# A three-layer kernel: the first layer's up product by Strassen's scheme, weight factors formed once a block, sums on GpSimd

### What is the reference?

```python
def _attn_ref(q, k, v, g_norm):                 # 4 x 8 heads, 576 tokens, 64 each
    kv = np.einsum('bhsd,bhse->bhde', k, v)
    out = np.einsum('bhsd,bhde->bhse', q, kv)
    rms = np.sqrt(np.mean(out * out, axis=-1, keepdims=True) + 1e-06)
    return out / rms * g_norm

def _moe_ref(x, w_in, w_out):                   # x 2304 x 512, w_in 512 x 2048, w_out 2048 x 512
    h = x @ w_in
    sp = np.where(h > 20.0, h, np.log1p(np.exp(np.minimum(h, 20.0))))
    g = h * np.tanh(sp)                         # mish
    return g @ w_out

def _moe2_ref(x, w_in, w_out, g_ln):            # w_in 512 x 1024, w_out 1024 x 512
    h = x @ w_in
    e = np.exp(h - np.max(h, axis=-1, keepdims=True))
    sm = e / (np.sum(e, axis=-1, keepdims=True) + 1e-09)
    solu = h * sm
    mu, var = solu.mean(-1, keepdims=True), solu.var(-1, keepdims=True)
    return ((solu - mu) / np.sqrt(var + 1e-06) * g_ln) @ w_out

# reference: _moe2_ref(_moe_ref(_attn_ref(...) as 2304 x 512))
```

### What was edited?

The step is now a pair of hidden chunks, `p` and `p + 8`. The up product of a pair is a 2 x 2 block product: the model width in two halves, the two hidden chunks, and the block's tokens in two halves. Seven products of half the tokens replace eight. The factors of the weights are no longer kept for the whole kernel: `w_in` is loaded anew in every block, a pair at a time (`raw`), and its seven factors are formed on the way, with four sums on GpSimd. The factors of the tokens are formed once a block, also with four sums on GpSimd. ScalarE and VectorE take the seven products out of PSUM and add them up before mish. The first two tile pairs of the second layer have their token sums on GpSimd as well. The core of the diff:

```diff
+ORDER1 = [Q5, Q1, Q2, Q3, Q6, Q7, Q4]
+ORDER0 = [Q5, Q1, Q3, Q6, Q7, Q2, Q4]
+WEIGHTS_AT = [0, 5, 1, 4, 3, 6, 2]
+PIECE_OF = {Q1: 0, Q2: 1, Q3: 1, Q5: 2, Q7: 2, Q6: 3, Q4: 3}
...
+            def load_raw(s):
+                if s >= 2:
+                    sp.wait_ge(wl_done, s - 1)
+                p = s % NP1
+                sp.dma_start(raw[s % 2].rearrange("p a b -> p (a b)"), w_in[:, p * UNIT:(p + 1) * UNIT]
+                             ).then_inc(raw_in[s % 2], 16)
...
+            def block_sums(i):
+                t0, n = BLOCKS[i]
+                h, done = n // 2, 4 * i
+                b11, b12 = X[:, 0:2, t0:t0 + h], X[:, 0:2, t0 + h:t0 + n]
+                b21, b22 = X[:, 2:4, t0:t0 + h], X[:, 2:4, t0 + h:t0 + n]
+                pool.wait_ge(att_x, KC if i == 0 else NT)
+                if i >= 1:
+                    pool.wait_ge(xs_lo_done, 4 * i)
+                nc.gpsimd.tensor_tensor(xt[:, 0:2, 0:h], b11, b12, ALU.subtract).then_inc(x_sums, 1)
+                nc.gpsimd.tensor_tensor(xt[:, 0:2, h:n], b12, b22, ALU.subtract).then_inc(x_sums, 1)
+                pool.wait_ge(x_sums, done + 2)
+                nc.gpsimd.tensor_tensor(xt[:, 2:4, h:n], xt[:, 0:2, h:n], b11, ALU.subtract).then_inc(x_sums, 1)
+                pool.wait_ge(x_sums, done + 3)
+                nc.gpsimd.tensor_tensor(xt[:, 2:4, 0:h], xt[:, 2:4, h:n], b21, ALU.add).then_inc(x_sums, 1)
+            def factor_sums(s):
+                r, done = raw[s % 2], 4 * s
+                pool.wait_ge(wl_first, s + 1)
+                nc.gpsimd.tensor_tensor(r[:, 2, :], r[:, 3, :], r[:, 2, :], ALU.add).then_inc(w_sums, 1)
+                pool.wait_ge(w_sums, done + 1)
+                nc.gpsimd.tensor_tensor(r[:, 3, :], r[:, 0, :], r[:, 3, :], ALU.add).then_inc(w_sums, 1)
+                pool.wait_ge(w_sums, done + 2)
+                nc.gpsimd.tensor_tensor(r[:, 0, :], r[:, 2, :], r[:, 0, :], ALU.add).then_inc(w_sums, 1)
+                pool.wait_ge(w_sums, done + 3)
+                nc.gpsimd.tensor_tensor(r[:, 1, :], r[:, 1, :], r[:, 0, :], ALU.add).then_inc(w_sums, 1)
...
+            factor_sums(0)
+            block_sums(0)
+            for s in range(1, NS):
+                factor_sums(s)
+                if s % NP1 == NP1 - 3 and s // NP1 + 1 < NB:
+                    block_sums(s // NP1 + 1)
+            pair_sums(0)
+            pair_sums(1)
...
+            def up(s, q):
+                i, p = divmod(s, NP1)
+                h, r = BLOCKS[i][1] // 2, s % 2
...
+                        pe.wait_ge(att_x, NT)
+                elif q == Q5:
+                    pe.wait_ge(u12_done, s)
+                elif q == Q1:
+                    pe.wait_ge(uv_kept, s)
+                elif q == Q7:
+                    pe.wait_ge(ur_done, s)
+                elif q == Q2:
+                    pe.wait_ge(u21_done, s)
+                if q == Q5:
+                    pe.wait_ge(wl_done, s + 1)
+                elif q == Q3:
+                    pe.wait_ge(u5_kept, s + 1)
+                elif q == Q6:
+                    pe.wait_ge(u1_kept, s + 1)
+                elif q == Q4:
+                    pe.wait_ge(u11_done, s + 1)
+                if p == 0:
+                    pe.wait_ge(xs_lo_done, 4 * i + PIECE_OF[q] + 1)
+                dst = bank[:, BANK_OF[q], 0:h]
+                at, cols = {Q1: (0, 0), Q2: (1, 0), Q3: (1, h), Q5: (3, 0), Q7: (3, h), Q4: (5, 0), Q6: (5, h)}[q]
+                for c in range(2):
+                    w_hi, w_lo = wr_hi[r][:, WEIGHTS_AT[q], c, :], wr_lo[r][:, WEIGHTS_AT[q], c, :]
+                    row, col = (0, c * h) if q == Q1 else (at + c, cols)
+                    x_hi, x_lo = xs_hi[:, row, col:col + h], xs_lo[:, row, col:col + h]
+                    f, l = c == 0 and not ONTO[q], c == 1 and q not in (Q1, Q5)
+                    nc.tensor.matmul(dst, w_hi, x_hi, start=f, stop=False, skip_group_check=True)
+                    nc.tensor.matmul(dst, w_hi, x_lo, start=False, stop=False, skip_group_check=True)
+                    last = nc.tensor.matmul(dst, w_lo, x_hi, start=False, stop=l, skip_group_check=True)
+                last.then_inc(u_done, 1)
...
-            up(1, (0, 1))
             turn_x(NT - 1)
-            up(1, (2, 3))
-            for s in range(2, NS):
-                down(s - 2)
-                up(s)
-            pe.wait_ge(stage_used, 2 * U1)
-            down(NS - 2)
+            up(0, Q7)
+            up(0, Q2)
+            up(0, Q4)
+            for s in range(1, NS):
+                for q in ORDER1:
+                    up(s, q)
+                down(s - 1)
...
+            def keep_u5(s):
+                h, n = BLOCKS[s // NP1][1] // 2, BLOCKS[s // NP1][1]
+                act.wait_ge(u_done, after(s, Q5))
                 if s >= 2:
                     act.wait_ge(glo_done, s - 1)
-                nc.scalar.activation(gb[s % 2][:, 0:n], h_ps[s % 4][:, 0:n], ACT.Mish).then_inc(g_done, 1)
+                nc.scalar.activation(hc[s % 2][:, 1, h:n], bank[:, BANK_OF[Q5], 0:h], ACT.Copy).then_inc(u5_kept, 1)
...
+            def keep_uv(s):
+                h = BLOCKS[s // NP1][1] // 2
+                act.wait_ge(u_done, after(s, Q6))
+                if s >= 1:
+                    act.wait_ge(ur_done, s)
+                nc.scalar.activation(v2[:, 0:h], bank[:, BANK_OF[Q6], 0:h], ACT.Copy).then_inc(uv_kept, 1)
+            def gate(s):
+                n = BLOCKS[s // NP1][1]
+                act.wait_ge(u11_done, s + 1)
+                act.wait_ge(u12_done, s + 1)
+                nc.scalar.activation(hc[s % 2][:, 0, 0:n], hc[s % 2][:, 0, 0:n], ACT.Mish).then_inc(mish_done, 1)
+                act.wait_ge(u21_done, s + 1)
+                nc.scalar.activation(hc[s % 2][:, 1, 0:n], hc[s % 2][:, 1, 0:n], ACT.Mish).then_inc(mish_done, 1)
             def g_part(s):
-                n = BLOCKS[s // NJ][1]
-                act.wait_ge(g_done, s + 1)
+                n = BLOCKS[s // NP1][1]
+                act.wait_ge(mish_done, 2 * s + 2)
...
+            def factors_first(s):
+                act.wait_ge(raw_in[s % 2], 16 * (s // 2 + 1))
+                if s >= 2:
+                    act.wait_ge(u_done, 7 * (s - 1))
+                nc.scalar.activation(wr_hi[s % 2][:, 0:3, :, :].rearrange("p q c f -> p q (c f)"), raw[s % 2][:, 0:3, :],
+                                     ACT.Copy).then_inc(wh_done, 1)
+            def factors_second(s):
+                act.wait_ge(w_sums, 4 * s + 4)
+                nc.scalar.activation(wr_hi[s % 2][:, 3:7, :, :].rearrange("p q c f -> p q (c f)"), raw[s % 2][:, :, :],
+                                     ACT.Copy).then_inc(wh_done, 1)
...
+            def x_part(i, k):
+                if i == 0 and k == 0:
                     act.wait_ge(att_x, KC)
-                nc.scalar.activation(xs_hi[:, c, :], X[:, c, 0:TB], ACT.Copy).then_inc(xs_hi_done, 1)
+                if i >= 1:
+                    act.wait_ge(u_done, after(i * NP1 - 1, (Q1, Q3, Q7, Q4)[k]))
+                if k >= 2:
+                    act.wait_ge(x_sums, 4 * i + 4)
+                nc.scalar.activation(token_piece(i, k, xs_hi), token_piece(i, k, None), ACT.Copy).then_inc(xs_hi_done, 1)
...
+            for s in range(1, NS):
+                i, p = divmod(s, NP1)
+                keep_u5(s)
+                keep_u1(s)
+                if p == 1 and i >= 1:
+                    keep_acc(i - 1)
+                if s + 1 < NS:
+                    factors_second(s + 1)
+                keep_uv(s)
+                if p == NP1 - 1 and i + 1 < NB:
+                    for k in range(KC):
+                        x_part(i + 1, k)
                 gate(s)
                 g_part(s)
...
+                if s < NP1:
+                    split_out(s)
+                if s + 2 < NS:
+                    factors_first(s + 2)
...
+            def factors_first(s):
+                dve.wait_ge(wh_done, 2 * s + 1)
+                vec.tensor_tensor(wr_lo[s % 2][:, 0:3, :, :].rearrange("p q c f -> p q (c f)"), raw[s % 2][:, 0:3, :],
+                                  wr_hi[s % 2][:, 0:3, :, :].rearrange("p q c f -> p q (c f)"), ALU.subtract
+                                  ).then_inc(wl_first, 1)
+            def factors_second(s):
+                dve.wait_ge(wh_done, 2 * s + 2)
+                vec.tensor_tensor(wr_lo[s % 2][:, 3:7, :, :].rearrange("p q c f -> p q (c f)"), raw[s % 2][:, :, :],
+                                  wr_hi[s % 2][:, 3:7, :, :].rearrange("p q c f -> p q (c f)"), ALU.subtract
+                                  ).then_inc(wl_done, 1)
...
+            def take_u11(s):
+                h = BLOCKS[s // NP1][1] // 2
+                dve.wait_ge(u1_kept, s + 1)
+                dve.wait_ge(u_done, after(s, Q2))
+                vec.tensor_tensor(hc[s % 2][:, 0, 0:h], bank[:, BANK_OF[Q2], 0:h], hc[s % 2][:, 0, 0:h], ALU.add
+                                  ).then_inc(u11_done, 1)
+            def take_u_rest(s):
```

(164 more changed lines are left out.)

348 lines of the change are left out of this document (149 added, 199 removed).

### What does the profiler show before the change?

One profiled execution on the slowest core, in us unless ns is written; L12 is line 12 of the kernel. 1 busy time (PEld: TensorE's weight loads), 2 busy tenths in 40 slices (PEclk: granted clock), 3 DMA queues, 4 the chain that ended last, 5 costly groups with the idle time before them and its releaser, 6 DMA issues.

```text
span 659.0 us, 8719 instructions
## 1 busy us (share of the span) xinstructions
PE 644.0 (98%) x3426; PEld 541.3 (82%) x3426; DVE 274.3 (42%) x620; ACT 289.6 (44%) x513; POOL 1.4 (0%) x9
## 2 busy tenths in 40 slices
PE   6999999999999999999999999999899999999998
PEld 5887888888888899888888888888678788888886
DVE  0797333241111311411113214547866865675461
ACT  1687444322222232222222223447866767656652
POOL 0000000000000000000000000000000000000000
PEclk9999999999999999999999999999999999999999
DMA  8962333200000000000000012002000000000001
GB/s 328 420 248 70 120 98 96 65 1 0 1 0 1 0 2 1 1 1 1 0 1 0 17 48 58 7 0 65 0 17 33 16 33 32 17 17 32 25 25 48
DMA packets 9912, 32.08 MB, mean 49 GB/s; under 512 B 1296, under 2 KB 1424, under 8 KB 9360
## 3 DMA queue, kind: packets, MB, share of 16 engines
q1 hardware_dynamic: 9872, 31.53, 13.3%
HBM read 26.81 MB, written 4.72 MB: 48 GB/s over the span
## 4 chain that ended last, share of the span: by engine, by line
PE 89%; DVE 6%; ACT 2%; issue 2%; DMA 1%; DVEq 0%; ACTq 0%
PE bank L311 24%; PE bank L312 24%; PE bank L313 24%; PE bank L455 3%; PE bank L453 3%; PE bank L454 3%; PE bank L342 3%; PE bank L328 3%; PE bank L467 2%; PE bank L352 1%; DMA kvt<-kv_pairs 1%; DVE lnv L992 1%; DVE X L992 1%; DVE lt_lo L1001 0%; DVE xc_lo L947 0%
## 5 line engine op out<-in xcount | busy, mean ns | idle before, releaser
L887 DVE TENSOR_TENSOR g_lo<-gb,g_hi 128x512 fp32r<-128x512 f32 (+1 forms) x80 | 51.1, 638 | 263.5 <-ACT g_hi L549 263.5
L542 ACT ACTIVATE gb<-bank 128x512 f32<-128x512 f32 (+1 forms) x80 | 44.4, 555 | 263.4 <-PE bank L313 263.4
L311 PE MATMUL bank<-xs_hi,win_hi 128*128 128x512 f32 (+1 forms) x320 | 118.5, 370 | 0.2
L311 PE MATMUL bank<-g_hi,wout_hi 128*128 128x512 f32 (+1 forms) x320 | 117.8, 368 | 0.0
L313 PE MATMUL bank<-xs_hi,win_lo 128*128 128x512 f32 (+1 forms) x320 | 117.8, 368 | 0.0
L312 PE MATMUL bank<-xs_lo,win_hi 128*128 128x512 f32 (+1 forms) x320 | 117.8, 368 | 0.0
L312 PE MATMUL bank<-g_lo,wout_hi 128*128 128x512 f32 (+1 forms) x320 | 117.7, 368 | 0.0
L313 PE MATMUL bank<-g_hi,wout_lo 128*128 128x512 f32 (+1 forms) x320 | 117.7, 368 | 0.0
L311 PEld LDWEIGHTS bank<-xs_hi,win_hi 128*128 128x128 f32 x320 | 60.3, 189 | 11.5 <-DVE xs_lo L834 1.5
L311 PEld LDWEIGHTS bank<-g_hi,wout_hi 128*128 128x128 f32 x320 | 60.3, 189 | 10.3 <-issue 0.3
L313 PEld LDWEIGHTS bank<-xs_hi,win_lo 128*128 128x128 f32 x320 | 60.3, 188 | 10.0
(11 more groups left out here) (103 smaller groups left out, 712.9 us busy)
## 6 DMA issues: line engine op xcount, KB each, us to landing
stage<-w_out SPq DMA_DIRECT2D x12, 512.0 KB, 3.7
kvt<-kv_pairs SPq DMA_DIRECT2D x8, 640.0 KB, 11.2
qs<-qt SPq DMA_DIRECT2D x4, 1152.0 KB, 9.5
out<-ot SPq DMA_DIRECT2D x18, 256.0 KB, 2.0
kvt<-kv_pairs SPq DMA_DIRECT2D x8, 512.0 KB, 12.1
stage<-w_in SPq DMA_DIRECT2D x8, 512.0 KB, 3.5
w2raw<-w_in SPq DMA_DIRECT2D x4, 512.0 KB, 3.6
ident<-ident_in SPq DMA_DIRECT2D x1, 64.0 KB, 9.3
```

The lines of the kernel that those rows point to most:

```text
L311: nc.tensor.matmul(dst, w_hi, x_hi, start=start, stop=False)
L542: nc.scalar.activation(gb[s % 2][:, 0:n], h_ps[s % 4][:, 0:n], ACT.Mish).then_inc(g_done, 1)
L887: vec.tensor_tensor(g_lo[s % 2][:, 0:n], gb[s % 2][:, 0:n], g_hi[s % 2][:, 0:n], ALU.subtract).then_inc(glo_done, 1)
```

### How fast was the old version?

| | |
|---|---|
| time of the profiled execution | 660.83 us |
| span of its profile | 659.0 us |
| TensorE matmuls (PE) | busy 644.0 us, 98% of the span |
| weight loads (PEld) | busy 541.3 us, 82% |
| VectorE (DVE) | busy 274.3 us, 42% |
| ScalarE (ACT) | busy 289.6 us, 44% |
| GpSimd (POOL) | busy 1.4 us, 0% |
| share of the last chain on PE | 89% |

### Did it help?

The kernel now needs 12.7% more time.

With the change the kernel takes 745.41 us (median of 4 runs, 744.32 to 745.64) against 661.06 us of the kernel before: 1.127 times as long (95% interval 1.126 to 1.129), 84 us more.

A forecast was written before the change was run, and what follows sets the result against it. The prediction took a loop through the side engines to bound the 256-token block and to be level with TensorE at 512 tokens. Its terms were 661 + 25 - 10 + 5 + 5 + 3 = 689; it predicted 688 us, range 667 to 713.

The forecast's parts named there:

- the loop that the prediction named: Once a pair in layer one, from first factors back to next first factors: 10.4 us at 512 tokens, 8.85 at 256.
- the price of a GpSimd sum: Each of four dependent weight-factor sums per pair on GpSimd was taken as 0.65 us, between 0.425 and 0.85.
- the start, the borders and the hand-over: Token factors queue before mish at four block borders, 5 us lost; start and hand-over to layer two lose about 3.
- Loop "level with TensorE": In 512-token blocks, the loop's 10.4 us a pair equals TensorE's, so 24 pairs gain 10 us.
- The 256-token block, 25 us lost: In layer one's 256-token block, the loop takes 8.85 us a pair against 5.7, so 8 pairs lose 25 us.
- The first block, where the splits of w_out stand in the same queues, 5 us: In layer one's first block, w_out splits add 1.23 us a pair, so 7 pairs lose 5 us.
- The case for faster: In layer one, factors and sums overlap more, TensorE stays the limit in all blocks: about 651 us; chance of faster 0.14.

### Why the prediction had the direction and missed the size

The main cause of the 84 us is the loop that the prediction named: after the change each pair's weight factors wait for the mish and g_hi of an earlier pair, because ScalarE and VectorE take them in that order, and the four dependent GpSimd sums stand in the middle. Swapping that one order, so that the next factors go ahead of the mish, with no work removed, took the kernel from 745.4 to 702.3 us; leaving the sums out instead took it to 684.8 us. Both times a 512-token pair settled at 10.50 us instead of 11.07, which is near TensorE's own 42 x 0.119 + 24 x 0.227 = 10.45 us.

The forecast was slower, 688 us, range 667 to 713. The time was outside. Two steps failed: the price of a GpSimd sum (0.81 us and not 0.65), and the start, the borders and the hand-over (35 us and not 8). Term by term:

- **The price of a GpSimd sum** was taken as 0.65 us, from a range of 0.425 to 0.85. A 128x256 sum takes 0.73 us and the next starts 0.81 us after it, so four cost 3.24 us and not 2.6. The rest of the loop had the right size: 7.8 us at 512 tokens plus 3.24 makes 11.04 (measured 11.07), 6.25 plus 3.24 makes 9.49 at 256 (measured 9.47). One link was another: at 512 tokens the low parts of the first factors waited behind g_lo on VectorE (1.22 us), not for ScalarE's rounding (0.83 us), which the prediction had there. With 0.81 us the prediction's own sum gives 661 + 30 + 5 + 10 + 5 + 3 = 714 us; most of the 31 us that are left lie in two terms below, the last block and the borders with the start and the hand-over.
- **Loop "level with TensorE", so 24 pairs of 512 tokens gain 10 us.** The loop's and TensorE's period were both 10.4 us in the forecast, and a sum 0.16 us dearer turned the sign: the pairs lost 24 x 0.19 = 4.6 us. The forecast's centre was the corner of a maximum, from where it can only get worse.
- **The 256-token block, 25 us lost.** Measured 8 x (9.47 - 5.76) = 30 us by the period. With its up product done plainly and nothing else changed the kernel took 712.1 us, 33 less. With the loop broken (next factors ahead of the mish, and the loads of w_out one pair later) the same edit gave 16 us, most of which are TensorE's: where TensorE paced the block a Strassen pair took 7.57 us and a plain one 5.76, since 42 matmuls of 128 columns cost more than 24 of 256. The prediction said of these only that they hardly gain.
- **The first block, where the splits of w_out stand in the same queues, 5 us.** Measured 7 x (12.2 - 10.88) = 9.2 us, with the dearer sums in it. The prediction had no term for the queue of loads: once the next factors went ahead of the mish, putting the loads of w_out one pair later gave another 11 us (702.3 to 691.3), since the load of the next w_in had stood behind them.
- **Left out: the last block.** Its splits of the second layer's weight factors queue on the same two engines: 12.84 us a pair three times and 11.98 once, 6 us over 11.07. Before the change the pairs there took 10.88 us as elsewhere.
- **Borders, 5 us, and the start and the hand-over, 3 us.** Measured: 6.6 us at the attention's end, 8.8 in layer two, and 19.4 of layer one that no period explains (69.1 less 29.7, 4.6, 9.2 and 6.2). Of these 19.4 us, 8.2 lie between the first up matmul and the first g_hi (13.9 us, 5.7 before), the rest at the borders. Together 35 us where 8 were forecast, the largest miss. At the hand-over it was not the GpSimd sums: with them on VectorE the kernel still took 743.3 us. In the kernel with all of these edits (order, loads, plain 256-token block, copies at the hand-over moved), TensorE's transposes put back to where they stood before the change gave 4.4 us (671.8 to 667.4). What costs at the attention's end was not taken apart.
- **The case for faster**, TensorE the limit in all blocks, 651 us, was not reached by any run. With the loop broken TensorE does pace the blocks of 512, but the gain there is 10.88 - 10.50 = 0.38 us a pair, 12 us over 32 pairs, and the attention's end, layer one's start, the borders and the hand-over cost more than that: 667.4 us at best.

Still open is how much of the time is the clock's alone; no run changed the clock and nothing else. The changed kernel ran TensorE at the lower level for 44 us (1 before), the run without sums for 14. A narrow matmul starts every 0.21 us there and every 0.11 to 0.12 at the higher level, so the clock can be at most about half of those 44 us, 22 of the 84. The loop does not hang on it: the periods of 11.07 and 9.47 us were read where the granted clock was 1.00.

### What carries over to other kernels?

When a scheme trades matmuls for sums on the side engines, walk one whole period through every engine's queue, from an operation back to itself, and compare that with the period of the engine that paces. Busy shares (here 56% on VectorE, 53% on ScalarE, 22% on GpSimd) say nothing about it. If the two periods come out close (here 10.4 and 10.4 us in the forecast), put the order right before counting any gain: work for a later step goes ahead of the current step's long chain. And compare the gain per step (here 0.38 us of 10.88) with what the start, the borders and the hand-over will cost, before building.

### What did the runs show of the hardware?

**Two engines in SBUF.** A GpSimd sum that met a two-input instruction of VectorE took twice as long, and VectorE's was stretched too. From the timeline of the changed kernel with the first factors put ahead of the mish:

```profile
105.27 0.75 POOL L388 TENSOR_TENSOR raw<-raw 128x256 f32<-128x256 f32 x1 [6.08 <-DVE wr_lo L1006]
...
106.09 0.74 POOL L390 TENSOR_TENSOR raw<-raw 128x256 f32<-128x256 f32 x1
...
106.36 1.55 DVE L1083 TENSOR_TENSOR g_lo<-hc,g_hi 128x1024 fp32r<-128x1024 f32 x1 [1.18 <-ACT g_hi L712]
106.91 1.60 POOL L392 TENSOR_TENSOR raw<-raw 128x256 f32<-128x256 f32 x1
...
107.83 1.75 DVE L1019 TENSOR_TENSOR wout_lo<-stage,wout_hi 128x1024 fp32r<-128x1024 f32 x1
108.59 1.59 POOL L394 TENSOR_TENSOR raw<-raw 128x256 f32<-128x256 f32 x1
```

Alone the sum takes 0.74 us and the subtraction 1.22. By these rows the two seem to take turns rather than share: `g_lo` ends at 107.91 us and the third sum 0.60 us later; the `w_out` subtraction ends at 109.58 and the fourth sum 0.60 us later. The Trainium skill says in "GPSIMD Engine Reference", section 1, that GpSimd shares its SBUF interfaces with VectorE and contends with instructions that have two SBUF inputs; the trace agrees. Section 3 of the same page of the Trainium skill has a two-input add of 2048 elements 1.96 times as long on GpSimd as on VectorE; here, at 256 elements, it was 0.73 us to 0.425 (a subtraction of VectorE), 1.7 times, and 3.8 times when they met.

**Narrow matmuls.** In the changed kernel a matmul of 128 columns starts every 0.11 us, one of 256 every 0.12. At the start of the 256-token block the clock fell after TensorE had waited 1.3 us at 249.9 and gone on with matmuls of 128 columns:

```profile
251.40 0.28 PE L507 MATMUL bank<-xs_lo,wr_hi 128*128 128x128 f32 x1
...
251.51 0.28 PE L508 MATMUL bank<-xs_hi,wr_lo 128*128 128x128 f32 x1
...
253.68 0.41 PE L508 MATMUL bank<-xs_hi,wr_lo 128*128 128x128 f32 x1
...
253.89 0.41 PE L506 MATMUL bank<-xs_hi,wr_hi 128*128 128x128 f32 x1
```

From 253.3 us on one starts every 0.21 us, and this lasts 10.2 us, at a granted clock of 0.5, 1.2 instead of 2.4 GHz. One of 256 columns also starts every 0.21 us there. In all the changed kernel spent 44 us at that level. The Trainium skill, "TensorE: Matmul & The Clock Gate", section "LDWEIGHTS", gives a weight load as its columns over 1.2 in ns, 107 ns for 128 columns. That is near the 0.11 us between two matmuls; but a weight load itself takes 0.19 us in these traces, so the loads overlap, and no run here shows that they set the pace.
